# The head of the first window: own buffer and own programs for the second head, w_out loaded in two parts

**Profiler page.** The page is one execution under the profiler, slowest core; times in us unless marked ns, Lnnn a source line. Parts: engine busy times, 40 slices in busy tenths (PEclk is TensorE's granted clock), DMA queues, the critical chain, the costliest instruction groups (busy, mean ns, idle before and its releaser), DMA issues.

```text
span 1051.5 us, 20746 instructions
## 1 busy us (share of the span) xinstructions
PE 1029.4 (98%) x6960; PEld 979.1 (93%) x6960; DVE 701.6 (67%) x1626; ACT 599.6 (57%) x1213; POOL 571.8 (54%) x840
## 2 busy tenths in 40 slices
PE   4999999999999999999999999999999999999998
PEld 4999999999999999999999999999998999889997
DVE  5799997777777777677677343465577566686542
ACT  5687877666566666566666333444455434644532
POOL 5677778656667566576565421344444444454342
PEclk8999999999999999999999999999999999999999
DMA  6343421221212112121220211251223421241201
GB/s 171 105 115 106 127 55 46 49 63 31 65 46 53 48 46 54 47 64 31 64 48 24 79 32 32 85 176 44 80 81 101 141 80 44 78 140 53 69 21 60
DMA packets 112007, 74.97 MB, mean 71 GB/s; under 512 B 64544, under 2 KB 96288, under 8 KB 111904
## 3 DMA queue, kind: packets, MB, share of 16 engines
q1 hardware_dynamic: 111904, 73.66, 25.5%
HBM read 55.05 MB, written 9.44 MB: 61 GB/s over the span
## 4 chain that ended last, share of the span: by engine, by line
PE 90%; DVE 4%; DMA 2%; issue 2%; ACT 1%; SPq 1%; POOL 0%; DVEq 0%; ACTq 0%
PE acc_ps L677 18%; PE tr_ps L811 15%; PE sc_ps L838 11%; PE acc_ps L689 10%; PE sc_ps L606 8%; PE tr_ps L620 6%; PE acc_ps L659 6%; PE acc_ps L838 5%; PE acc_ps L716 4%; PE acc_ps L635 3%; PE acc_ps L644 1%; DVE uo_lo L1439 1%; PE acc_ps L661 1%; PE acc_ps L639 1%; DMA uo_raw<-u_dram 1%
## 5 line engine op out<-in xcount | busy, mean ns | idle before, releaser
L1560 POOL TENSOR_SCALAR prob<-prob,row_inv,p_add 128x576 f32<-128x576 f32 (+1 forms) x160 | 133.4, 834 | 121.7 <-DVE row_inv L1242 121.7
L1690 POOL TENSOR_TENSOR g_lo<-gate,g_hi 128x384 fp32r<-128x384 f32 x96 | 103.3, 1087 | 106.0 <-ACT g_hi L1125 106.0
L677 PE MATMUL acc_ps<-x_hi,w_hi 128*128 128x288 f32 x512 | 156.1, 305 | 2.4 <-POOL x_lo L1677 2.0
L677 PE MATMUL acc_ps<-x_lo,w_hi 128*128 128x288 f32 x512 | 150.8, 295 | 0.0
L677 PE MATMUL acc_ps<-x_hi,w_lo 128*128 128x288 f32 x512 | 150.7, 294 | 0.0
L1119 ACT ACTIVATE gate<-h_sb 128x384 f32<-128x384 f32 x96 | 50.5, 527 | 163.1 <-DVE h_sb L1453 163.1
L1227 DVE SCALAR_TENSOR_TENSOR prob<-sc_ps,thresh,prob 128x576 f32<-128x576 f32 (+1 forms) x160 | 129.6, 810 | 20.1 <-ACT prob L886 19.5
L1213 DVE TENSOR_REDUCE neg_max<-sc_ps 128x1 f32<-128x576 f32 (+1 forms) x160 | 120.0, 750 | 27.7 <-PE sc_ps L606 27.7
L1453 DVE TENSOR_TENSOR h_sb<-tr_ps,part_sb 128x384 f32<-128x384 f32 x96 | 53.2, 554 | 120.8 <-PE tr_ps L811 120.8
L606 PE MATMUL sc_ps<-k_st,q_st 128*128 128x288 f32 x640 | 120.7, 312 | 4.9 <-DVE prob L1227 3.5
L886 ACT ACTIVATE prob<-sc_ps,neg_max 128x576 f32<-128x576 f32 (+1 forms) x160 | 119.2, 745 | 5.7 <-DVE neg_max L1213 4.7
(11 more groups left out here) (131 smaller groups left out, 2857.2 us busy)
## 6 DMA issues: line engine op xcount, KB each, us to landing
w_f<-in_moe_w_in_dram SPq DMA_DIRECT2D x48, 256.0 KB, 4.4
wo_f<-in_moe_w_out_dram SPq DMA_DIRECT2D x24, 512.0 KB, 3.8
k_st<-k_st SPq DMA_DIRECT2D x62, 144.0 KB, 2.5
u_dram<-u_sb SPq DMA_DIRECT2D x32, 144.0 KB, 1.7
out_dram<-o_sb SPq DMA_DIRECT2D x18, 256.0 KB, 2.3
qk_nat<-in_q_dram SPq DMA_DIRECT2D x32, 128.0 KB, 2.2
qk_nat<-in_k_dram SPq DMA_DIRECT2D x32, 128.0 KB, 2.4
v_raw<-in_v_dram SPq DMA_DIRECT2D x32, 128.0 KB, 2.2
```

What stands on the lines that cost most here:

```text
L677: last = nc.tensor.matmul(acc[:, 0:HALF], w[:, kt, m * P:(m + 1) * P], x[:, kt, cols], start=(kt == 0 and w is hi and x is x_hi), stop=(kt ...
L1560: nc.gpsimd.tensor_scalar(p, p, row_inv[0:m, s % 2:s % 2 + 1], p_add[0:m, :], ALU.mult, ALU.add).then_inc(normed, 1)
L1690: nc.gpsimd.tensor_tensor(g_lo[g % 2][:, quarter, :], gate[:, quarter, :], g_hi[g % 2][:, quarter, :].bitcast(F32), ALU.subtract).then_inc ...
```

**Old kernel.**

| | before |
|---|---|
| median of 3 runs | 1053.5 us (1052.57 to 1053.87) |
| the profiled execution, its time | 1053.3 us |
| its span in the profile | 1051.5 us |
| TensorE busy (matmul) | 1029.4 us, 98% |
| VectorE busy | 701.6 us, 67% |
| ScalarE busy | 599.6 us, 57% |
| GpSimd busy | 571.8 us, 54% |

**Task.**

```python
def _attn_ref(q, k, v, tau):
    scores = scale * np.matmul(q, k.transpose(0, 1, 3, 2))
    thresh = np.max(scores, axis=-1, keepdims=True) - tau
    scores = np.where(scores >= thresh, scores, -1000000000.0)
    scores = scores - np.max(scores, axis=-1, keepdims=True)
    attn = np.exp(scores)
    attn = attn / (np.sum(attn, axis=-1, keepdims=True) + 1e-09)
    return np.matmul(attn, v)

def _moe_ref(x, w1, w2, w3, w_out):
    a = x @ w1
    b = x @ w2
    h = a * b @ w3
    return h @ w_out

def _moe2_ref(x, w_in, w_out):
    h = x @ w_in
    g = h * (1.0 / (1.0 + np.exp(-h)))
    return g @ w_out
```

**Change tried.** Head 1's q and k get a buffer of their own (`qk_next`, in the place of `pt_lo`, which is written later), with semaphores of their own, and are loaded right behind head 0's. The load of w_out's first two blocks goes ahead of that of v, and its last two follow the swap of head 1's k. Each engine has a written-out program for the tiles 0 to 6 in place of the iteration h = -1 of the loop (and, on ScalarE and VectorE, h = 0): the second head's `qk`, `k` and `q` come ahead of every `w3t`, the splits of w_out are spread among the tiles, and VectorE now makes six of the eight low parts of w_out and GpSimd two (before four and four). The first `w34` (its second half of w_out's rows) waits only when it comes to it. The second part of the first `w34` uses bank 1 in place of bank 0.

The diff, cut to its core:

```diff
@@ -169,6 +170,7 @@
     qk_raw = qk_nat[:, :, :, :].bitcast(F32)
     p_rem, _ = place("p_rem", [P, NT, 2 * REM], F32R)
     pv_tmp, _ = place("pv_tmp", [P, 2, HALF], F32)
+    qk_next, _ = place("qk_next", [P, 2, NT, D], F32, PT_LO)
     uo_hi, e = place("uo_hi", [P, 7, 2, NH], F32R, D0)
     uo_raw, _ = place("uo_raw", [P, 7, 2, NH], F32, e)
     uo_lo, e = place("uo_lo", [P, 7, 2, NH], F32R, e)
...
@@ -266,15 +269,15 @@
 
     def first_jobs():
 
-        jobs = [(("q", 0), 0), (("k", 0), 1), (("qk", 0), 0), (("w3t", 0, 0), 1)]
-        for h in range(-1, H):
-            if h >= 0:
-                jobs += [(("rem", h), 1)]
+        jobs = [(("q", 0), 0), (("k", 0), 1), (("qk", 0), 0)]
+        jobs += [(("qk", 1), 0), (("k", 1), 1), (("q", 1), 0)]
+        jobs += [(("w3t", 0, 0), 1), (("w3t", 0, 1), 0), (("w3t", 1, 0), 1), (("w34", 0, 0), 0), (("w34", 0, 1), 1)]
+        for h in range(H):
+            jobs += [(("rem", h), 1)]
             jobs += [(("qk", h + 2), 0), (("k", h + 2), 1), (("q", h + 2), 0)]
             if h < H - 1:
                 jobs += [(("w3t", h + 1, 1), 1)]
-            if h >= 0:
-                jobs += [(("pv", h, 0), 0), (("pv", h, 1), 1)]
+            jobs += [(("pv", h, 0), 0), (("pv", h, 1), 1)]
             if h < H - 1:
                 jobs += [(("w34", h + 1, 0), 0), (("w34", h + 1, 1), 0)]
             if h < H - 2:
...
@@ -414,19 +417,27 @@
 
         return 1 if g == 0 else g // 2 if wf_of(g) else (g - 1) // 2 + 2
 
+    def raw_qk(g, n):
+        return qk_next[:, n, :, :] if fixed(g) and g == 1 else qk_raw[:, n, :, D:2 * D]
+
+    def raw_qk_landed(g, n):
+
+        if fixed(g) and g <= 1:
+            return (qk_landed, qk_next_landed)[g][n], 32
+        return qk_landed[n], 32 * g
+
     def raw_u(c):
         return uo_raw if c == 0 else u_f
 
     def sp_until(sp, *waits):
-        wait_aside(sp, (cleared, 2), *waits)
+        wait_aside(sp, (cleared, 3), *waits)
 
     def sp_load_qk(sp, g):
 
         for n, src in enumerate((q_rows, k_rows)):
-            head = one_head(src, g)
-            sp.dma_start(qk_raw[:, n, 0:FULL, D:2 * D],
-                         head[0:FULL * P].rearrange("(t p) d -> p t d", p=P)).then_inc(qk_landed[n], 16)
-            sp.dma_start(qk_raw[0:REM, n, FULL, D:2 * D], head[FULL * P:S]).then_inc(qk_landed[n], 16)
+            head, raw, landed = one_head(src, g), raw_qk(g, n), raw_qk_landed(g, n)[0]
+            sp.dma_start(raw[:, 0:FULL, :], head[0:FULL * P].rearrange("(t p) d -> p t d", p=P)).then_inc(landed, 16)
+            sp.dma_start(raw[0:REM, FULL, :], head[FULL * P:S]).then_inc(landed, 16)
 
     def sp_load_v(sp, g, odd):
 
...
@@ -463,15 +474,14 @@
 
     def sp_start(sp):
 
-        sp.wait_ge(cleared, 2)
+        sp.wait_ge(cleared, 3)
         sp_load_qk(sp, 0)
         sp.dma_start(tau_sb[:, :], tau.partition_broadcast(P).rearrange("p a b -> p (a b)")).then_inc(tau_landed, 16)
+        sp_load_qk(sp, 1)
+        sp_load_w3(sp, 0)
+        sp_load_wo(sp, 0)
+        sp_load_wo(sp, 1)
         sp_load_v(sp, 0, 0)
-        sp_load_w3(sp, 0)
-        wait_all(sp, ready(0, *head_jobs(0)))
-        sp_load_qk(sp, 1)
-        for n in range(4):
-            sp_load_wo(sp, n)
 
     def sp_load_w(sp, n):
 
...
@@ -483,6 +493,9 @@
         sp_start(sp)
         for h in range(LAST // NT + 1):
             sp_swap_k(sp, 0, h + 1, [("k", h + 1), ("qk", h + 1)])
+            if h == 0:
+                sp_load_wo(sp, 2)
+                sp_load_wo(sp, 3)
             sp_until(sp, *ready(0, *head_jobs(h + 1)))
             sp_load_qk(sp, h + 2)
             if h < H - 1:
...
@@ -703,14 +716,15 @@
         acc = acc_ps[:, bank, :]
         if begin == 0:
             since(pe, bank_free[bank], n - 1)
-            if m == 0 and i == 0:
-                pe.wait_ge(wo_hi_made, 4)
-                pe.wait_ge(wo_lo_made, 8)
         cols = slice(m * DM // 2, (m + 1) * DM // 2)
         for kt in range(begin, end):
             e, part = divmod(kt, W3T_PARTS)
             if m == 0 and part == 0:
                 wait_read(pe, 0, ("w3t", i, e))
+                if i == 0:
+                    pe.wait_ge(wo_hi_made, 2 * (e + 1))
+                    pe.wait_ge(wo_lo_made, 6 * e if e else 2)
+                    pe.wait_ge(wo_rest_made, 2)
             hi, lo = w3t_hi[(2 * i + e) % 3], w3t_lo[(2 * i + e) % 3]
             for n, (w, x) in enumerate(((hi, wo_hi), (hi, wo_lo), (lo, wo_hi))):
                 last = nc.tensor.matmul(acc[:, 0:DM // 2], w[:, part, :], x[:, kt, cols],
...
@@ -742,12 +756,34 @@
             pe_job(pe, 0, name)
         pe_scores(pe, 0, 0)
         pe_scores(pe, 0, 1)
+        pe.wait_ge(qk_hi_made, 4)
+        pe.wait_ge(qk_lo_made, 4)
+        job("qk", 1)
+        job("k", 1)
+        job("q", 1)
+        scores(2)
         job("w3t", 0, 0)
-        for h in range(-1, H):
+        scores(3)
+        job("w3t", 0, 1)
+        transpose(0)
+        scores(4)
+        transpose(1)
+        scores(5)
+        scores(6)
+        job("w3t", 1, 0)
+        transpose(2)
+        w34(0, 0, 0, KF // 2)
+        transpose(3)
+        scores(7)
+        w34(0, 0, KF // 2, KF)
+        w34(0, 1, 0, KF)
+        for h in range(H):
             at = (h + 1) * NT
-            transpose(at - 2)
+            if h > 0:
+                transpose(at - 2)
             job("rem", h)
-            scores(at + 2)
+            if h > 0:
+                scores(at + 2)
             pe.wait_ge(qk_hi_made, 2 * (h + 3))
             pe.wait_ge(qk_lo_made, 2 * (h + 3))
             job("qk", h + 2)
...
@@ -760,22 +796,15 @@
             job("pv", h, 0)
             scores(at + 4)
             job("pv", h, 1)
-            if h >= 0:
-                w34(h + 1, 0, 0, KF // 2)
+            w34(h + 1, 0, 0, KF // 2)
             scores(at + 5)
-            if h >= 0:
-                w34(h + 1, 0, KF // 2, KF)
+            w34(h + 1, 0, KF // 2, KF)
             transpose(at + 1)
             scores(at + 6)
             transpose(at + 2)
-            if h < 0:
-                job("w3t", h + 2, 0)
-                w34(h + 1, 0, 0, KF)
-                w34(h + 1, 1, 0, KF)
-            else:
-                w34(h + 1, 1, 0, KF // 2)
-                job("w3t", h + 2, 0)
-                w34(h + 1, 1, KF // 2, KF)
+            w34(h + 1, 1, 0, KF // 2)
+            job("w3t", h + 2, 0)
+            w34(h + 1, 1, KF // 2, KF)
 
     def pe_window(pe, b):
         for s, jobs in slots(b).items():
...
@@ -1006,22 +1035,46 @@
         act_split_qk(act, 0, 1)
         for name in head_jobs(0):
             act_job(act, 0, name)
-        for h in range(-1, H + 1):
+        split(1, 0)
+        split(1, 1)
+        exp(0)
+        job("qk", 1)
+        exp(1)
+        job("k", 1)
+        job("q", 1)
+        act_wo_half(act, 0)
+        job("w3t", 0, 0)
+        exp(2)
+        act_wo_half(act, 1)
+        exp(3)
+        job("w3t", 0, 1)
+        pt(0)
+        act_wo_half(act, 2)
+        exp(4)
+        split(2, 0)
+        act_split_v(act, 0, 0)
+        pt(1)
+        act_wo_half(act, 3)
+        exp(5)
+        job("w3t", 1, 0)
+        pt(2)
+        split(2, 1)
+        exp(6)
+        pt(3)
+        job("w34", 0, 0)
+        for h in range(1, H + 1):
             at = h * NT
-            split(h + 1, 1)
-            exp(at + 1)
-            job("w3t", h, 0)
+            if h > 1:
+                split(h + 1, 1)
+                exp(at + 1)
+                job("w3t", h, 0)
             job("w34", h - 1, 1)
-            if h == 0:
-                act_wo_half(act, 0)
-            pt(at - 2)
+            if h > 1:
+                pt(at - 2)
             job("rem", h - 1)
             x(h, 0)
-            if h == 0:
-                act_wo_half(act, 1)
-            if 0 <= h <= H:
-                since(act, scores_ready, h * NT)
-                since(act, k_swapped[(h + 1) % 2], 32 * ((h + 1) // 2))
+            since(act, scores_ready, h * NT)
+            since(act, k_swapped[(h + 1) % 2], 32 * ((h + 1) // 2))
             job("qk", h + 1)
             pt(at - 1)
             job("k", h + 1)
...
@@ -1032,19 +1085,14 @@
             w(h, 2)
             x(h, 2)
             w(h + 1, 0)
-            if h == 0:
-                act_wo_half(act, 2)
             job("pv", h - 1, 0)
             exp(at + 3)
             w(h + 1, 1)
             x(h, 3)
-            if h == 0:
-                act_wo_half(act, 3)
             pt(at)
             split(h + 2, 0)
             exp(at + 4)
-            if 0 <= h <= H:
-                act_split_v(act, 0, h)
+            act_split_v(act, 0, h)
             job("pv", h - 1, 1)
             job("w34", h, 0)
             pt(at + 1)
...
@@ -1278,10 +1327,10 @@
             cols = slice(m * DM // 2, (m + 1) * DM // 2)
             nc.vector.tensor_tensor(w34_lo[:, i, cols], acc[:, 0:DM // 2], w34_hi[:, i, cols].bitcast(F32), ALU.subtract).then_inc(bank_free[bank], 1)
 
-    def dve_wo_lo(dve, n):
-
```

(91 more changed lines are left out.)

**Estimate beforehand.** TensorE bound after 40 us; before it VectorE to 33.8, products 4.3, bank 1, rem 0.66, reaching 39.8 against 39.93: 0.1 us gained, plus 1 us estimated behind it. 1053.5 - 1 = 1052.5 us, range 1048.5 to 1056.5.

**Effect.** New time over old: 1.0014, so close to no change.

| | before | after |
|---|---|---|
| median of 20 runs each | 1053.31 us | 1054.67 us |
| range | 1052.21 to 1054.80 | 1053.42 to 1056.48 |
| the profiled execution, its time | 1053.3 us | 1054.96 us |
| its span in the profile | 1051.5 us | 1053.2 us |

The ratio is 1.0014, with a 95% interval of 1.0008 to 1.002: the kernel is slower by 0.14%, about 1.4 us.

A forecast was written before the change was run, and what follows sets the result against it.

The forecast's parts named there:

- the 0.2% that had the highest chance: Whole kernel: time within 0.2% of the kernel before, chance 0.38; faster by more 0.36, slower by more 0.26.
- TensorE is the bound after 40 us, and only the moment at which it gets there counts: From 40 us on: TensorE busy for 98% of the span; the new head counts only by when TensorE reaches that part.
- An earlier VectorE saves 1 us more behind it: Behind the start of TensorE's gapless part: earlier VectorE work saves an estimated 1 us, beyond 0.1 us from the chain.
- The chain of the second head's q and k comes some 3 us earlier: Program head: q and k no longer wait for the first head's transposes or ScalarE's w_out splits; some 3 us earlier.
- The last split of w_out ends at 33.8 without any gap: VectorE from its first maximum at 10.85: 23 us of summed work to the last w_out split, ending at 33.8 us.
- Then 36 products in 4.3 us: TensorE after the last w_out split: the last 36 products of w34 take 4.3 us, ending at 38.1.
- the way to slower: TensorE waits for the last w_out splits at half clock; 36 products take 8.6 in place of 4.3 us: 1056.8 us.
- About 1 us for the bank that rem shares with the second part of w34: Before the first rem: a copy and a subtraction on the shared bank take about 1 us, to 39.1.

**Why the prediction was wrong.**

The measured cause of the loss: TensorE's granted clock stood at half (0.50, 1.2 GHz) through most of the last 36 products of the first w34, which then took 7.26 us. In another execution of the very same kernel, with the clock at 1.00 there, they took 4.56 us, and the whole span was 1050.1 us in place of 1053.2. In the first of the two the clock fell, at about 32.1 us, while TensorE stood idle for 3.67 us, waiting for VectorE's last two splits of w_out; with products repeated in that wait, which add work and let nothing begin earlier, the profiled execution had the clock at 1.00 throughout, the products took 4.56 us, and the median of 11 runs came to 0.9997 of the time before, where the changed kernel has 1.0014 (1.0007 in a second set; from the latter it differs by no more than the noise).

How far this holds: where in the span the clock was at half is known of two executions of the changed kernel. For the other 29 there is the mean clock of the whole execution, which was 0.997 or less in 25 of them, as in the first profile.

What the forecast said, step by step. It was 1052.5 us, 1 us below the kernel before; the measured 1054.67 us is within its range of 1048.5 to 1056.5, and within the 0.2% that had the highest chance, but the direction was wrong: the ratio of 1.0014 is slower beyond its interval.

- "TensorE is the bound after 40 us, and only the moment at which it gets there counts." Right. In six profiles of the changed kernel and its variants that moment (the transposes of the third head's q and k) ran from 38.54 to 42.28 us and the span from 1050.1 to 1053.2, in nearly the same order. The changed kernel's two executions had 42.28 with 1053.2 and 39.26 with 1050.1; all of w_out loaded at the start had 41.03 with 1051.8; the wait filled 39.92 with 1051.7; the last splits put ahead 39.88 with 1050.6; both of these 38.54 with 1050.2. It holds to about 1 us: 39.92 and 39.88 have spans 1.1 us apart, and the kernel before had 39.86 with 1051.5.
- "An earlier VectorE saves 1 us more behind it." Not seen: with the moment at 39.92 and 39.88, where the kernel before has 39.86, two variants (the wait filled; the last splits put ahead) took 0.9997 and 0.9995 of its time. Both intervals take in no difference, and the second takes in 1 us less (0.9986) as well, so it isn't ruled out. This 1 us, an estimate without a row, was nearly all of the gain that was forecast.
- "The chain of the second head's q and k comes some 3 us earlier." Right and more: the copy of its q, the last of that chain on ScalarE, began at 14.43 in place of 18.58 us.
- "The last split of w_out ends at 33.8 without any gap." It ended at 32.53. The sum added durations, but VectorE's operations overlap (a threshold and a denominator of 0.21 us each began 0.13 us apart), and that outweighed the contention with GpSimd (a pair of splits 1.90 us in place of 1.27).
- "Then 36 products in 4.3 us." This is the step that failed. The time is right at full clock (4.56), but they took 7.26. That case stood in the prediction as the way to slower, with 8.6 us and 1056.8; it should have been in the sum. The forecast reckoned with a TensorE that waits for these splits, but carried over the full clock of the kernel before, in which TensorE was busy for all of 28:30, the clock came back to 1.00 at about 29.9, and the products followed at 30.18 with no such wait.
- "About 1 us for the bank that rem shares with the second part of w34." Right: 0.92 us in all six profiles of the changed kernel and its variants.

The sum of the forecast, with the measured terms: 32.78 + 7.26 + 0.92 (from the end of the products to rem) + 0.66 + 0.67 for the small transposes behind rem gives 42.29; the profile has 42.28. The forecast left those last 0.67 us out and compared the end of rem's transposes, 39.8, with the beginning of those of the third head's q and k, 39.93. That the measured time lies so near the forecast is in part luck: the products took 3.0 us more than summed, and the splits let them begin 1.0 us earlier than summed. The execution at full clock had it at 39.26 and took 1051.85 us, below the 1052.5 of the forecast.

The Trainium skill, in "TensorE: Matmul & The Clock Gate", Part 1 (What's actually happening), says that a hardware monitor sets the clock by how busy the array has lately been, and that the moment of the change differs between runs of one kernel. The two executions of the changed kernel agree: the same wait of 3.6 us met a falling clock in one and not in the other.

Of the 4 us won at the start 0.6 are left even at full clock (39.26 against 39.86). What takes the rest is the wait for VectorE (3.62 us in that execution). VectorE was busy for 9.82 of 10 us in 20:30, with two more of the eight splits of w_out than before, and the last of them ends at 32.53, where before all were done at about 25.5. The first w34 now waits for VectorE where it used to find its operands. With the last two splits put ahead of the split w3t_lo and a mask, the products began 1.19 us earlier and the kernel took 0.9995 of the time before, against 1.0014; put ahead and with the wait filled, 0.9984.

What stays open: in how many executions the clock is at half during the products, and where in the span it is at half in most executions of the kernel before. The profile of the latter, with the clock at half from 16.2 to 29.9 us and a mean of 0.993, is an uncommon one: 4 of 48 executions had 0.993. They took 1051.86 to 1053.71 us, with a median of 1053.17 against 1053.1 of all, so a long time at half cost nothing there that can be seen. What VectorE's two additional splits cost by themselves was not run alone.

**What to carry to other kernels.**

Where a reordering leaves TensorE waiting a few microseconds, look at what comes right behind the wait: if that is dense work on the critical chain, price it at either level of the clock, and give the half clock a share in the sum and not only in the list of risks. Ahead of 36 dense products the half clock here cost 2.7 us beyond the wait; the executions of the kernel before that had the clock at half for some 13.7 us, earlier in the program by its profile, were not longer than its others. Putting an operand's last split ahead of other work of its engine helped here (0.9995 of the time before, in place of 1.0014), and repeating products in the wait is a cheap way to find out what the clock is worth. One profiled execution does not tell it, as the two of the same kernel here differ by 3.1 us; the mean clock of all executions, where it is on record, helps.

**What the runs showed of the hardware.**

- One program, two executions, nearly the same wait of TensorE (3.67 and 3.62 us): the clock was 0.50 behind one and 1.00 behind the other. In the second the clock had been at 0.50 in 24:26, TensorE had then been busy throughout 24:28, and it was back at 1.00 before the wait. That alone does not spare the products: with all of w_out loaded at the start the clock was at 0.50 from 20.0 to about 26.8, back at 1.00 before a wait of 3.65 us, and fell again at about 33.6.
- The clock can also fall after TensorE has resumed: with a wait of 2.49 us it fell at about 32.1, and TensorE had been at work since 31.59. It was at half until about 35.6 there (3.4 us), and from about 32.1 to 38.9 (6.8 us) in the changed kernel, with TensorE gapless from 32.78.
- VectorE's and GpSimd's operations slowed each other, but not in every pairing: a pair of splits took 1.90 us, one of them 1.30 in place of 0.68, beside GpSimd's split of q and k and a norm of 1.78, where a norm's mean is 0.84. Another pair took 1.27 us, its usual time, beside a norm of 1.63. The Trainium skill, "GPSIMD Engine Reference", 1. Specifications, says that GpSimd shares its way to the on-chip memory with VectorE, and that VectorE's instructions with two operands in that memory contend; the first pair and both norms agree, the second pair shows no such delay.
